# Attention and two MLP layers on one core: the rounded high part of the probabilities computed by a second exponential from PSUM

**Trace summary.** The page is one execution under the profiler, slowest core; times in us unless marked ns, Lnnn a source line. Parts: engine busy times, 40 slices in busy tenths (PEclk is TensorE's granted clock), DMA queues, the critical chain, the costliest instruction groups (busy, mean ns, idle before and its releaser), DMA issues.

```text
span 888.7 us, 12815 instructions
## 1 busy us (share of the span) xinstructions
PE 842.7 (95%) x4129; PEld 691.7 (78%) x4129; DVE 441.3 (50%) x767; ACT 364.6 (41%) x512; POOL 470.2 (53%) x351
## 2 busy tenths in 40 slices
PE   6899999999999975979999999999999999999997
PEld 5688888888888754758878887888788888888886
DVE  6556555555555541644454446444644444444442
ACT  2477777777777743223433333333211121111111
POOL 3266676777768862634444443444444444444441
PEclk9999999999999997989999999999999999999999
DMA  7334544445443303222322222222222243334211
GB/s 184 93 81 113 125 121 108 99 106 125 128 91 81 113 10 112 81 71 79 104 79 96 94 94 94 94 94 94 95 95 94 95 145 103 102 99 143 95 48 47
DMA packets 48923, 87.26 MB, mean 98 GB/s; under 512 B 10976, under 2 KB 13024, under 8 KB 48880
## 3 DMA queue, kind: packets, MB, share of 16 engines
q1 hardware_dynamic: 48368, 85.53, 33.3%
q10 hardware_dynamic: 512, 1.18, 0.6%
HBM read 63.00 MB, written 3.24 MB: 75 GB/s over the span
## 4 chain that ended last, share of the span: by engine, by line
PE 90%; issue 4%; DVE 2%; POOL 2%; ACT 1%; DMA 0%; ACTq 0%; DVEq 0%; POOLq 0%
PE o_ps L951 14%; PE sm_ps L951 14%; PE s_ps L932 5%; PE st_ps L932 5%; PE s_ps L934 5%; PE s_ps L933 5%; PE st_ps L933 5%; PE st_ps L934 5%; PE s_ps L887 4%; PE st_ps L900 4%; PE s_ps L889 4%; PE st_ps L902 4%; PE o_ps L917 4%; PE o_ps L922 4%; PE o_ps L919 4%
## 5 line engine op out<-in xcount | busy, mean ns | idle before, releaser
L472 POOL TENSOR_TENSOR w_in_lo<-w_in_raw,w_in_hi 128x512 fp32r<-128x512 f32 x94 | 121.5, 1292 | 281.2 <-DVE w_out_hi L784 281.2
L430 POOL TENSOR_TENSOR p_lo<-probs,p_hi 128x768 fp32r<-128x768 f32 x96 | 180.4, 1885 | 91.6 <-ACT p_hi L521 91.2
L710 DVE TENSOR_REDUCE neg_max<-s_ps 128x1 f32<-128x768 f32 x93 | 89.0, 957 | 98.8 <-PE s_ps L889 98.2
L473 POOL TENSOR_TENSOR w_out_lo<-w_out_raw,w_out_hi 128x512 fp32r<-128x512 f32 x94 | 121.9, 1297 | 0.0
L514 ACT ACTIVATE probs<-st_ps 128x768 f32<-128x768 f32 x96 | 77.7, 809 | 51.4 <-PE st_ps L902 50.2
L932 PE MATMUL st_ps<-x_hi,w_in_hi 128*128 128x512 f32 (+1 forms) x192 | 77.6, 404 | 20.5 <-POOL w_out_lo L473 18.9
L521 ACT ACTIVATE p_hi<-probs 128x768 fp32r<-128x768 f32 x96 | 81.1, 845 | 2.5
L932 PE MATMUL s_ps<-x_hi,w_in_hi 128*128 128x512 f32 (+1 forms) x192 | 76.0, 396 | 5.9 <-POOL w_out_lo L473 5.5
L933 PE MATMUL st_ps<-x_lo,w_in_hi 128*128 128x512 f32 (+1 forms) x192 | 76.9, 400 | 0.0
L934 PE MATMUL st_ps<-x_hi,w_in_lo 128*128 128x512 f32 (+1 forms) x192 | 76.6, 399 | 0.0
L815 DVE TENSOR_TENSOR hid_lo<-hid_f,hid_hi 128x512 fp32r<-128x512 f32 x96 | 74.8, 779 | 3.3
(11 more groups left out here) (119 smaller groups left out, 1860.1 us busy)
## 6 DMA issues: line engine op xcount, KB each, us to landing
w_in_raw<-in_w_in SPq DMA_DIRECT2D x96, 256.0 KB, 2.6
w_out_raw<-in_w_out SPq DMA_DIRECT2D x96, 256.0 KB, 2.9
qk_raw<-in_qk SPq DMA_DIRECT2D x16, 384.0 KB, 3.4
v_raw<-in_v SPq DMA_DIRECT2D x16, 192.0 KB, 3.4
qa<-qk_hi SPq DMA_DIRECT2D x16, 192.0 KB, 2.5
qb<-qk_hi SPq DMA_DIRECT2D x16, 192.0 KB, 3.0
inv_all<-inv_dram SPq DMA_DIRECT2D x16, 192.0 KB, 3.2
out_y<-y_out SPq DMA_DIRECT2D x12, 256.0 KB, 3.5
```

The source lines that it names most:

```text
L430: pool.tensor_tensor(p_lo[:, g % 3], probs[:, g % 3], p_hi[:, g % 3].bitcast(f32), ALU.subtract).then_inc(p_lo_ready, 1)
L472: pool.tensor_tensor(w_in_lo[:, s], w_in_raw[:, s], w_in_hi[:, s].bitcast(f32), ALU.subtract).then_inc(wl_ready, 1)
L473: pool.tensor_tensor(w_out_lo[:, s], w_out_raw[:, s], w_out_hi[:, s].bitcast(f32), ALU.subtract).then_inc(wl_ready, 1)
L710: dve.tensor_reduce(neg_max[:, n % 2, j:j + 1], score_ps(n, j)[:, 0:S], X, ALU.max, negate=True).then_inc(max_ready, 1)
```

**Timings so far.**

| | before |
|---|---|
| median of 3 runs | 892.3 us (890.63 to 892.53) |
| profiled execution, time | 890.46 us |
| profiled execution, span | 888.7 us |
| PE busy | 842.7 us (95%) |
| ACT busy | 364.6 us (41%) |
| POOL busy | 470.2 us (53%) |
| DVE busy | 441.3 us (50%) |
| share of PE in the chain that ended last | 90% |

**Computes.**

```python
def _attn_ref(q, k, v, centroids):
    ...
    mask = q_assign[:, :, :, None] == k_assign[:, :, None, :]
    scores = scale * np.matmul(q, k.transpose(0, 1, 3, 2))
    scores = np.where(mask, scores, -1000000000.0)
    scores = scores - np.max(scores, axis=-1, keepdims=True)
    attn = np.exp(scores)
    attn = attn / (np.sum(attn, axis=-1, keepdims=True) + 1e-09)
    return np.matmul(attn, v).astype(np.float32)

def reference(**kwargs):
    ...
    x = np.ascontiguousarray(attn_out.transpose(0, 2, 1, 3)).reshape(B * S, H * D)
    x = _moe_ref(x=x, **moe_kwargs)      # softplus(x @ w_in) @ w_out
    return _moe2_ref(x=x, **moe2_kwargs) # hard-swish(x @ w_in) @ w_out
```

**Change tried.**

`high` now takes the exponential of st_ps itself, with the rounded p_hi as its output, and stands ahead of `exps` for each tile. `exps` reads st_ps a second time and writes the full tile probs. `score_t` waits for both reads before it overwrites st_ps, as does the first product of the MLP that uses the same PSUM, and `low` waits for both of its inputs. The smaller ScalarE operations that stood between the two steps of a tile now stand behind or ahead of the pair.

```diff
             def low(n, i):
                 g = NT * n + i
                 pool.wait_ge(p_hi_ready, g + 1)
+                pool.wait_ge(exp_ready, g + 1)
...
             def high(n, i):
                 g = NT * n + i
-                act.wait_ge(exp_ready, g + 1)
+                act.wait_ge(scores_t, g + 1)
                 if g >= 3:
                     act.wait_ge(pv, g - 2)
-                act.activation(p_hi[:, g % 3], probs[:, g % 3], ACT.Copy).then_inc(p_hi_ready, 1)
+                act.activation(p_hi[:, g % 3], st_ps[:, 0:S], ACT.Exp, scale=SCALE).then_inc(p_hi_ready, 1)
...
             for n in range(NH):
                 a, b, c = n + 1 < NH, n + 2 < NH, n + 3 < NH
+                high(n, 0)
                 exps(n, 0)
-                high(n, 0)
                 if b:
                     onehot_q(n + 2)
+                high(n, 1)
                 exps(n, 1)
                 if n:
                     o_copy(n - 1)
-                high(n, 1)
+                high(n, 2)
                 exps(n, 2)
-                high(n, 2)
                 if c:
                     split_high(n + 3)
                 if a:
                     max_to_high(n + 1, 0)
+                high(n, 3)
                 exps(n, 3)
-                high(n, 3)
                 if a:
                     v_higher(n + 1)
+                high(n, 4)
                 exps(n, 4)
                 if a:
                     max_to_high(n + 1, 1)
-                high(n, 4)
                 if n % 2 == 0 and n >= 4:
                     x_high((n - 4) // 2)
+                high(n, 5)
                 exps(n, 5)
-                high(n, 5)
...
                 if n or i:
                     pe.wait_ge(exp_ready, NT * n + i)
+                    pe.wait_ge(p_hi_ready, NT * n + i)
...
                 out_product(NH - 1, 4)
                 pe.wait_ge(exp_ready, NT * NH)
+                pe.wait_ge(p_hi_ready, NT * NH)
                 first_product(0, 0, 2, 2)
```

**Forecast.** TensorE was taken to set the attention stage's time, so waits matter: 7 to 9 us from about 46 tight slots plus about 2 us in the last head, plus 9 to 11 us; 902.0 us, range 896.5 to 908.5.

**Effect.** The edit cost 1.2% of the run time.

The changed kernel took 901.89 us (median of 4 runs, 901.02 to 903.21) against 891.95 us (median of 4) before: a ratio of 1.0115, 95% interval 1.0095 to 1.0134. It is slower by 9.9 us.

A forecast was written before the change was run, and what follows sets the result against it.

The forecast's parts named there:

- tight tiles: Behind a head's second, fourth and sixth tile: 0.15 to 0.2 us lost each, about 46 slots, 7 to 9 us.
- the last head: Three slots holding only an output product: 1.84 us apart before, about 2.65 after; with some overlap about 2 us added.
- The step from two operations to a distance: Load to next load at three tiles per head: 1.02 + 0.73 + 0.81 + 0.05 to 0.1 gives 2.61 to 2.66 us, against 2.46.
- its restart: TensorE resumes about 0.14 us after the activation's end (308.03 to 308.17), of which some 0.1 us is the weight load.
- The bias copies and the maxima find room in ScalarE's gaps: ScalarE's small operations in the attention stage: they fit into its idle time; no time was added for them.
- long enough to hide both reads: The other three slots of a head are 3 us and longer, so the two ScalarE reads cost nothing there.
- The strongest rival: Second read released within 2.46 us, last head's 1.12 us wait shrinks as x copy moves ahead: about 891 us; faster 0.03.
- GpSimd gets its pair no later than before: GpSimd's two inputs per tile in the attention stage arrive no later than before the change; no time added.
- the granted clock: TensorE's clock in the attention stage: read as full from 180 to 240 us; no term for it in the sum.

**Why the kernel got slower, and what of the prediction held.**

The prediction said that TensorE sets the time in the attention stage, that the change hands the transposed scores in PSUM back one ScalarE operation later, and that this costs 7 to 9 us at the tight tiles and about 2 us in the last head: 902.0 us. Measured were 901.89 us, against 891.95 us before, a ratio of 1.0115 (1.0095 to 1.0134). The tight tiles are the second, fourth and sixth of a head, behind which TensorE has least other work. A distance is the time from the first weight load of one tile of transposed scores to that of the next.

**Main cause: the later release of the one PSUM tile.** Behind the second, fourth and sixth tile the distance was 2.44 to 2.46 us; after the change it is 2.56, 2.58 and 2.76 us. When TensorE was let go after the first of the two ScalarE operations, with the second reading SBUF, all three returned to 2.44 to 2.46 us. When the old copy from SBUF was kept and only its end was made a condition for TensorE, the kernel took 912.01 us and the distances rose to 2.80 to 2.83 us. So it is not the second exponential and not its source that cost, but how long after the products the last operation that TensorE waits for ends. ScalarE's total does not matter: it fell from 364.6 to 353.5 us.

**Second cause: the copy of the head's output was moved behind the pair.** From the first load of the second head to that of the fifteenth, 13 heads, the kernel before takes 241.1 us and the changed one 249.0 us, 7.9 us more. With the early release and the copy still behind the pair it was 244.9 us, so the late copy by itself costs 3.8 us. With the late release and TensorE's similarities moved ahead of the product that waits for the copy (in twelve of the 13 heads) it was 247.0 us, so the late release by itself costs about 5.9 us. The two overlap, since TensorE, held longer, finds the copy further on (the distance behind the third tile is 5.03 us with the early release and 4.88 us with the late one). With both undone it was 241.1 us again.

The kernel's time is a weaker witness than these distances. With both undone it took 897.04 us and not 892: its trace loses 5.9 us behind the last tile of the fifteenth head, where a cast of VectorE lasted 7.02 us beside GpSimd's operations and TensorE waited 4.79 us for what came of it. With the early release alone it took 899.84 us, and with the similarities moved 903.25 us.

**The step from two operations to a distance** was right in form: 1.00 to 1.02 us from the load to ScalarE's start, 0.71 us to the second exponential, 0.80 us for it, 0.05 us to the restart, together 2.57 us. The prediction used 1.02, 0.73, 0.81 and 0.05 to 0.1 and got 2.61 to 2.66 us, so that its 0.15 to 0.2 us per tight tile was too much for two of the three, which lost 0.12 us. That the two exponentials overlap by about 0.1 us is seen in the changed kernel's trace, where the first starts at 187.40, lasts 0.81 us, and the second starts at 188.11. The Trainium skill (ScalarE: Activation LUTs, What ACT_TABLE_LOAD costs) gives about 93 ns for back-to-back activations; the trace agrees with 0.10 us.

**Missed: the waits that stand behind the one that holds.** Behind the sixth tile the loss is 0.30 us, not 0.12. There TensorE restarts 0.23 us after ScalarE's end, behind the second and fourth 0.05 us. The trace shows TensorE's semaphore instructions. At the first tile of a head the condition on the full tile, which comes true last, stands first; it is followed by the one on the high part and by the one on the row maxima at the load itself (188.95, 189.07 and 189.14 us, after ScalarE's end at 188.91). At the other tiles the condition on the high part stands first, is met while the second exponential still runs, and the one that holds is the load's own. With one condition left to go through behind the one that held, the restart took 0.11 us, in the kernel without the added wait (distance 2.65 us) and, behind all three tight tiles, 0.11 to 0.12 us in the kernel that kept the copy. The Trainium skill (Perfetto Trace Analysis, Identifying Dependency Chains) says that instructions that wait on several engines may have separate semaphore instructions ahead of them. The trace agrees: the added wait's line has 95 of them of 51 ns each, and the first tiles of the heads have 15 more on the line of the other wait:

```profile
L900 PEldq EVENT_SEMAPHORE  x95: 51/51/51, 34.3 to 337.8; - x95
L899 PEldq EVENT_SEMAPHORE  x15: 51/51/51, 54.1 to 320.3; - x15
```

The prediction had taken its restart from the one place in the trace before where TensorE waited at the first tile of a head, 308.03 to 308.17 us, and had put 0.1 of the 0.14 us down to the weight load. In that trace the load itself stands at 308.14 us, so 0.11 us passed ahead of it:

```profile
308.14 0.30 PEld L900 LDWEIGHTS st_ps<-qa,ka 112*128 112x128 f32 x2 [1.40 <-issue]
```

**Missed: "The bias copies and the maxima find room in ScalarE's gaps".** The copy of the previous head's output, moved behind the pair, ends at 195.54 us in one head of the changed kernel, and the head's first output product, which waits for it, starts at 195.66 instead of about 195.5. In the kernel before this product started 0.20 us after the copy's end and did not wait. The distance behind the third tile, which the prediction called long enough to hide both reads, grew by 0.14 us. With TensorE's similarities put ahead of that product it fell from 4.88 to 4.71 us; with the copy moved back between the two operations and the early release it was 4.74 us, as before.

**The errors nearly cancel, and that 902.0 lies 0.1 us from the result is luck.** Per head the 13 heads grew by 0.61 us: 0.12 + 0.14 + 0.12 + 0.30, less 0.02 and 0.05 behind the first and fifth tile. Two tight tiles lost less than the prediction said, one lost more, and the copy came on top; the prediction had 7 to 9 us in all from the tight tiles. In the first head and in the MLP the two kernels differ for reasons that it has no term for, as said below.

**The last head.** The prediction had 2 us. The last two heads together lost 2.4 us, the last one by itself 1.9 us (from its first tile's load to its last tile's, 16.2 us before and 18.1 us after). The three distances with only an output product in them grew by 0.70 us each (1.87 to 2.57 us once, 1.99 to 2.69 us twice). The strongest rival had the 1.12 us wait at the start of the last head shrinking, because a copy that ScalarE does between two tiles there moves ahead. It was 1.19 us. With the early release it was 0.37 us, so the rival was right about the copy, and the second read took the gain away.

**Held: GpSimd.** The prediction said that GpSimd gets its pair no later than before. The second of the two operations ends 2.52 us after the tile's weight load, before 2.71 us, and TensorE waited for none of the low parts between 60 and 300 us.

**Not predicted: the granted clock.** The prediction read it as full from 180 to 240 us and had no term for the rest. In the profile of the changed kernel it stood at the 1.2 GHz level for 13.7 us from 30 us on, in the first profile of before for 3.4 us, and the second head came 3.9 us later. More than half of this comes without the change: a second profile of the unchanged kernel had it low for 10.2 us and the second head 2.2 us later. Against that profile the changed kernel's first head loses 1.7 us, heads two to fourteen 7.9 us and the last two 2.4 us, 12.0 us at the last tile; the spans (900.9 and 891.3 us) differ by 9.5 us. At two places of the MLP, where TensorE waits equally long in both (5.5 and 2.1 us for the splits of the weights), the unchanged kernel had the lower granted clock. Busy time by stretch of the second place, the unchanged kernel's second profile and the changed kernel's:

```profile
448.70:460.70 12.00, 9.88 (x37) 7.73 (x36) 5.86 (x10) 3.36 (x6) 5.20 (x4) 0.86 0.27 89
```

```profile
460.00:472.00 12.00, 9.88 (x44) 7.87 (x43) 7.07 (x13) 3.15 (x5) 5.40 (x5) 1.00 0.27 89
```

TensorE is busy for the same 9.88 us and gets through 44 products instead of 37. At the first place the clock was 0.79 against 0.89. There the unchanged kernel loses 1.4 us of its lead and here 1.6 us; elsewhere it gains 0.5 us, and of 12.0 us 9.5 are left.

The clock does not explain the loss. Of the four runs of the changed kernel two had a mean granted clock of 0.984 and a span of 899.2 us; the kernel before at 0.984 had 888.6 to 888.9 us. At 0.979 the changed kernel had 900.9 and 901.4 us, the kernel before 889.9 to 891.8 us. Whether the change lengthens the early low stretch stays open: it was 13.7 to 17.1 us in the four profiles with the late release and 3.4 to 10.2 us in the four without, one profile of each kernel and two of the unchanged one. Nor is it shown what moves the later low stretches.

**What to carry to other kernels.**

When a PSUM tile exists once and TensorE is full, add up how long it takes until the last operation that TensorE waits for has ended, and compare that with the shortest stretch of other work that TensorE has; the reading engine's busy time says nothing about it. In this kernel it was better to read the tile once from PSUM, hand it back, and do the second pass from SBUF. When TensorE waits for several things, look which condition comes true last and how many are gone through behind it. When operations are put in a new order, follow the ones that merely moved: a copy that had ended 0.20 us before its product started became the one that is waited for, and cost up to 3.8 us over 13 heads.

**What was not expected of the hardware.**

- TensorE's restart took 0.05 us after the end of the ScalarE operation that held it where that condition was the load's own, 0.11 to 0.12 us where one more condition had to be gone through behind it, and 0.23 us where two had to. The number of conditions alone made no difference: with one added ahead of the load's own it stayed 0.05 us.
- A VectorE cast of 0.41 us took 7.02 us while GpSimd's operations ran back to back. In the kernel before three of its first four casts of MLP weights took about 2 us each, about as long as one GpSimd operation. TensorE waited 4.8 us behind it, in a kernel whose thirteen steady heads took the same 241.1 us as before.
- The length of the early low clock changed between two executions of the same kernel, 3.4 and 10.2 us, and the second head began 2.2 us later.
